# Attention of batches 1 to 3 placed between the matmuls of two feed-forward layers that run together on 512-token blocks

## What was changed

Attention of batch 0 runs alone, as before. Then the work goes in units: block 0 layer one, block 0 layer two, block 1 layer one, and so on, with four blocks of 512 tokens and a last one of 256. A unit has 36 slots: 24 of 12 matmuls (gate or value of one tile), then 12 down products. After each slot's matmuls TensorE gets a piece of attention, one head in 8 slots, so that batches 1, 2 and 3 lie in blocks 0, 1 and 2. `x_t` is a ring of 1152 tokens; layer one's result goes straight from PSUM into the split operand `xs` of layer two. All 12 hidden tiles of a unit stay in `u_all`; the sigmoid is made from Tanh. In the mixed part the scores have two PSUM banks and the transposes one (before three and two). The norm of the next block is computed in the last slots of layer two. All loops are unrolled.

```diff
-    T = 384
-    BLOCKS = TOKENS // T
+    T = 512
+    BLOCKS = (TOKENS + T - 1) // T
+    RING = 2 * S
...
-        x_t = sb(ctx, "x_t", [P, KT, TOKENS])
+        x_t = sb("x_t", [P, KT, RING])
+        xs = sb("xs", [P, 2, KT, T], F32R)
+        u_all = sb("u_all", [P, FT, T])
...
+        def s_bank(n, u):
+            return (n * USES + u) % 3 if n <= FIRST else 4 + u % 2
+        def pt_bank(n, i):
+            return (6, 3)[(n * TILES + i) % 2] if n < FIRST else 6
...
+        def act_rms(act, blk):
+            n = block_tokens(blk)
+            act.wait_ge(ss_ready, blk + 1)
...
+            nc.scalar.activation(rinv[:, 0:n], psum[:, SS_BANK, 0:n], ACT.Sqrt, bias=eps_col[:, :], scale=1.0 / DM
+                                 ).then_inc(rms_done, 1)
+        def dve_prep(dve, blk, c):
...
+            for o, r, w in pieces(blk):
+                mul = nc.vector.scalar_tensor_tensor(out=x[:, o:o + w], in0=x_t[:, c, r:r + w], scalar=g_col[:, c:c + 1],
+                                                     in1=rinv[:, o:o + w], op0=ALU.mult, op1=ALU.mult)
...
+            nc.vector.tensor_copy(xs[:, HI, c, 0:n], x[:, 0:n]).then_inc(prep_hi, 1)
...
+            nc.vector.tensor_tensor(xs[:, LO, c, 0:n], x[:, 0:n], xs[:, HI, c, 0:n].bitcast(FP32), ALU.subtract
+                                    ).then_inc(prep_done, 1)
...
+        def pe_gate_val(pe, w, f, a):
+            blk, m = divmod(w, 2)
+            i, n, bank = w * FT + f, block_tokens(blk), 2 * (f % 2) + a
...
+            for c in range(KT):
+                if f == 0 and a == 0:
+                    if m == 0:
+                        pe.wait_ge(prep_done, blk * KT + c + 1)
+                    else:
+                        pe.wait_ge(y_lo_done, blk * KT + c + 1)
+                for j, (ww, xx) in enumerate(PASSES):
+                    mm = nc.tensor.matmul(psum[:, bank, 0:n], gv_sp[i % 2][:, ww, a, c, :], xs[:, xx, c, 0:n],
+                                          start=c == 0 and j == 0, stop=c == KT - 1 and j == 2)
+            mm.then_inc(v_ready if a else g_ready, 1)
...
+        def pe_down(pe, w, f):
...
+            pe.wait_ge(wo_lo_done, i + 1)
+            pe.wait_ge(u_lo_done, i + 1)
...
+        def act_y_hi(act, w, c):
+            n = block_tokens(w // 2)
+            act.wait_ge(y_ready, y_before(w) + c + 1)
+            nc.scalar.activation(xs[:, HI, c, 0:n], psum[:, c, 0:n], ACT.Copy).then_inc(y_hi_done, 1)
...
+        STEP = 8
+        def att_at(w, slot):
+            blk, m = divmod(w, 2)
+            t = m * SLOTS + slot
+            if blk + 1 >= B or t >= H * STEP:
+                return None, t
+            return (blk + 1) * H + t // STEP, t % STEP
...
+        @block.vector
...
+                    if has_s and 1 <= j <= 6:
+                        dve_z(dve, m, j - 1)
+                    f, i = slot // 2, w * FT
+                    if slot < SLOTS_A:
+                        if slot % 2 == 0 and f:
+                            dve_u(dve, w, f - 1)
+                        if slot % 2 == 1:
+                            dve_silu(dve, w, f)
+                    else:
+                        f = slot - SLOTS_A
+                        if f == 0:
+                            dve_u(dve, w, FT - 1)
+                        if f + 1 < FT:
+                            dve_wo(dve, i + f + 1)
+                            dve_u_lo(dve, w, f + 1)
+                    if att:
...
+                        if slot in (29, 32) and w + 1 < UNITS:
+                            dve_gv(dve, i + FT + (slot - 29) // 3)
+                        if layer == 1 and blk + 1 < BLOCKS:
+                            if slot == 31:
+                                dve_rinv(dve, blk + 1)
+                            if slot >= 32:
+                                dve_prep(dve, blk + 1, slot - 32)
...
+        @block.tensor
...
+            for w in range(UNITS):
+                blk, layer = divmod(w, 2)
+                for slot in range(SLOTS):
+                    if slot < SLOTS_A:
+                        pe_gate_val(pe, w, slot // 2, slot % 2)
+                    else:
+                        pe_down(pe, w, slot - SLOTS_A)
+                    n, j = att_at(w, slot)
+                    if n is not None:
+                        if j < USES and n + 1 < HEADS:
+                            pe_scores(pe, n + 1, j)
+                        if j == 0:
+                            pe_pt(pe, n, 0)
+                        if j == 1:
+                            pe_pt(pe, n, 1)
+                        if j == 2:
+                            pe_pv(pe, n, 0)
+                        if j == 3:
+                            pe_pt(pe, n, 2)
+                        if j == 4:
+                            pe_pt(pe, n, 3)
+                        if j == 5:
+                            pe_pt(pe, n, 4)
+                        if j == 6 and qkt_of(n):
+                            pe_qkt(pe, qkt_of(n), (n + 1) % 2)
+                        if j == 7:
+                            pe_pv(pe, n, 1)
+                            if n % 2 == 0 and qkt_of(n):
+                                pe_qkt(pe, qkt_of(n), 2)
+                    if slot == 30 and layer == 1 and blk + 1 < BLOCKS:
+                        pe_ss(pe, blk + 1)
```

More of the change, by code:

```diff
@@ L104, in attention_moe_program @@
         qkt_lo = sem("qkt_lo")
[L105 removed]
+        pads_zeroed = sem("pads_zeroed")
         v_hi = sem("v_hi")
@@ L156, in load_gv @@
[L156 to L172, removed]
+        HI, LO = 0, 1
@@ new lines, in qkt_bank, with probs, y_before, y_parts @@
+        def qkt_bank(p, u):
+            if p < 2:
+                return FIRST_QKT_BANKS[u]
+            return 5 if p >= 6 and u == 2 else 4
+        SS_BANK = 7
+        def probs(n):
+            return (probs01 + probs23)[n % 4] if n < FIRST else probs01[n % 2]
+        def y_before(w):
+            return sum(4 if u % 2 == 0 else block_tokens(u // 2) // P for u in range(w))
+        def y_parts(w):
+            return y_before(w + 1) - y_before(w)
+        def copied_before(blk):
+            return sum(block_tokens(b) // P for b in range(blk))
@@ new lines, in qkt_copies @@
+        def qkt_copies(p, u):
+            par, bank, both = p % 2, psum[:, qkt_bank(p, u), :], []
+            cols = slice(0, FULL * P) if u < 2 else slice(FULL * P, S)
+            w = cols.stop - cols.start
+            if u != 1:
+                for hh in range(2):
+                    part = slice(hh * D, hh * D + D)
+                    both.append((bank[part, 0:w], q_t[par][part, 0, hh, cols], q_t[par][part, 1, hh, cols]))
+            if u != 0:
+                o = 0 if u == 1 else w
+                both.append((bank[:, o:o + w], k_t[par][:, 0, cols], k_t[par][:, 1, cols]))
+            return both
@@ new lines, in pool_norm, with pe_pt @@
+        def pool_norm(pool, n):
+            pool.wait_ge(den_done, n + 1)
+            for i in range(TILES):
+                r, o = rows(i), P_OFF[i]
+                part = probs(n)[0:r, o:o + width(i)]
+                nc.gpsimd.tensor_scalar(part, part, rden[n % 4][0:r, i:i + 1], 1.0, ALU.mult, ALU.mult).then_inc(norm_done, 1)
+        def pe_pt(pe, n, i):
+            r, at = rows(i), n * TILES + i
+            bank = psum[:, pt_bank(n, i), :]
+            pe.wait_ge(norm_done, at + 1)
+            if at == 0:
+                pe.wait_ge(qkt_lo, 6)
+            elif n < FIRST:
+                if at > 1:
+                    pe.wait_ge(pt_lo_done, at - 1)
+            else:
+                pe.wait_ge(pt_lo_done, at)
+            for kb in range(i + 1):
+                o = P_OFF[i] + kb * P
+                mm = nc.tensor.transpose(bank[:, kb * r:(kb + 1) * r], probs(n)[0:r, o:o + P], ident[0:r, 0:r])
+            mm.then_inc(pt_ready, 1)
@@ new lines, in pt_views, with act_pt @@
+        def pt_views(n, i):
+            r, g = rows(i), int(i >= CUT)
+            src = psum[:, pt_bank(n, i), 0:(i + 1) * r]
+            if g == 0:
+                return src, [x[:, i * P:i * P + (i + 1) * P] for x in pt_a]
+            q0 = (i - CUT) * P
+            return src.rearrange("p (k c) -> p k c", c=r), [x[:, 0:i + 1, q0:q0 + r] for x in pt_b]
+        def act_pt(act, n, i):
+            src, (hi, _) = pt_views(n, i)
+            act.wait_ge(pt_ready, n * TILES + i + 1)
+            if n and i == 0:
+                act.wait_ge(pv_done, 2 * n - 1)
+            if n and i == CUT:
+                act.wait_ge(pv_done, 2 * n)
+            nc.scalar.activation(hi, src, ACT.Copy).then_inc(pt_hi_done, 1)
@@ L175, in pool_sq @@
-            apart(pool)
-            dst = sq_sum[:, bass.ds(tok, S)]
+            pool.wait_ge(sq_made, p - p // KT)
             nc.gpsimd.tensor_tensor(dst, dst, sq[:, :], ALU.add).then_inc(sq_added, 1)
[L179 to L190, removed]
@@ new lines, in qkt_of, with _ @@
+        def qkt_of(n):
+            p = (n + 1) // 2 + 1
+            return p if 6 <= p < PAIRS else None
```

(138 more changed lines are left out.)

1194 lines of the change are left out of this document (542 added, 652 removed).

## The computation

```python
# attention: q, k, v (4, 8, 576, 64), s (4, 8, 576), all fp32
scores = q @ k.T / sqrt(64)
cum = np.cumsum(np.maximum(s, 0.0), axis=-1)
bias = -(cum[:, :, :, None] - cum[:, :, None, :])
scores = np.where(causal, -1000000000.0, scores + np.minimum(bias, 0.0))
attn = softmax(scores)                       # max subtracted, sum + 1e-09
x = (attn @ v).transpose(0, 2, 1, 3).reshape(2304, 512)
# layer one: w_gate, w_val (512, 1536), w_out (1536, 512)
xn = x / rms(x) * rms_g
x = (silu(xn @ w_gate) * (xn @ w_val)) @ w_out
# layer two: the same without the norm, weights of its own
out = (silu(x @ w2_gate) * (x @ w2_val)) @ w2_out
```

## Baseline

| what | value |
|---|---|
| time, median of 3 runs | 1209.83 us |
| time of the profiled execution, by its span | 1209.7 us |
| PE busy | 1165.0 us (96%) |
| DVE busy | 810.3 us (67%) |
| ACT busy | 611.2 us (51%) |
| POOL busy | 159.1 us (13%) |
| granted TensorE clock, mean | 0.987 |
| chain that ended last | PE 74% |
| HBM traffic | 117 GB/s over the span |

### Its profile

One profiled execution on the slowest core, in us unless ns is written; L12 is line 12 of the kernel. 1 busy time (PEld: TensorE's weight loads), 2 busy tenths in 40 slices (PEclk: granted clock), 3 DMA queues, 4 the chain that ended last, 5 costly groups with the idle time before them and its releaser, 6 DMA issues.

```text
span 1209.7 us, 22115 instructions
## 1 busy us (share of the span) xinstructions
PE 1165.0 (96%) x6868; PEld 1095.3 (91%) x6868; DVE 810.3 (67%) x1608; ACT 611.2 (51%) x1221; POOL 159.1 (13%) x220
## 2 busy tenths in 40 slices
PE   4999999997999999999999999999999999999997
PEld 3787888875999999999999999999999999999997
DVE  6897989985757567585675656656566565565553
ACT  4897989984434344444444433434434444443432
POOL 3455656563000000000000000000000000000000
PEclk9998999996999999999999999999999999999999
DMA  7333333300434444434444444445444454444442
GB/s 184 99 99 85 88 86 94 92 20 18 130 116 119 131 126 134 130 104 139 121 131 130 129 131 123 120 123 157 131 127 145 122 152 130 130 146 127 145 130 62
DMA packets 238851, 142.35 MB, mean 118 GB/s; under 512 B 66448, under 2 KB 213904, under 8 KB 238800
## 3 DMA queue, kind: packets, MB, share of 16 engines
q1 hardware_dynamic: 235776, 135.78, 39.9%
q10 hardware_dynamic: 3024, 5.97, 1.4%
HBM read 136.91 MB, written 4.79 MB: 117 GB/s over the span
## 4 chain that ended last, share of the span: by engine, by line
PE 74%; DVE 1%; ACT 0%; issue 0%; POOLq 0%; POOL 0%; DVEq 0%
PE psum L741 49%; PE psum L776 24%; PE psum L183 0%; DVE rinv L194 0%; DVE gv_sp L702 0%; POOLq L675 0%; DVE u_raw L753 0%; DVE silu L751 0%; ACT u_sp L757 0%; ACT out_sb L786 0%; DVE x_n L723 0%; POOL sq L173 0%; ACT sig L747 0%; DVE xs L728 0%; DVE u_sp L761 0%
## 5 line engine op out<-in xcount | busy, mean ns | idle before, releaser
L741 PE MATMUL psum<-xs,gv_sp 128*128 128x384 f32 x3456 | 625.2, 335 | 1.0 <-DVE gv_sp L702 1.0
L741 PEld LDWEIGHTS psum<-xs,gv_sp 128*128 128x128 f32 x3456 | 604.5, 188 | 8.4 <-issue 1.4
L747 ACT ACTIVATE sig<-psum 128x384 f32<-128x384 f32 x144 | 70.9, 492 | 329.7 <-PE psum L741 329.6
L702 DVE TENSOR_TENSOR gv_sp<-raw_gv,gv_sp 128x1024 fp32r<-128x1024 f32 x144 | 176.7, 1227 | 61.5 <-ACT gv_sp L695 60.9
L751 DVE TENSOR_TENSOR silu<-psum,sig 128x384 f32<-128x384 f32 x144 | 80.0, 556 | 185.3 <-ACT sig L747 185.1
L757 ACT ACTIVATE u_sp<-u_raw 128x384 fp32r<-128x384 f32 x144 | 75.7, 526 | 192.1 <-DVE u_raw L753 192.1
L776 PE MATMUL psum<-wo_sp,u_sp 128*128 128x512 f32 x648 | 161.6, 393 | 0.8 <-DVE u_sp L761 0.8
L776 PE MATMUL psum<-u_sp,wo_sp 128*128 128x384 f32 x864 | 161.3, 334 | 0.0
L695 ACT ACTIVATE gv_sp<-raw_gv 128x1024 fp32r<-128x1024 f32 x144 | 151.2, 1051 | 5.2 <-issue 2.1
L776 PEld LDWEIGHTS psum<-u_sp,wo_sp 128*128 128x128 f32 x864 | 150.8, 188 | 0.0
L776 PEld LDWEIGHTS psum<-wo_sp,u_sp 128*128 128x128 f32 x648 | 120.5, 188 | 23.2 <-DVE u_sp L761 1.3
(11 more groups left out here) (77 smaller groups left out, 942.7 us busy)
## 6 DMA issues: line engine op xcount, KB each, us to landing
raw_gv<-in_moe_w_gate SPq DMA_DIRECT2D x144, 256.0 KB, 3.1
raw_gv<-in_moe_w_val SPq DMA_DIRECT2D x144, 256.0 KB, 3.6
raw_wo<-in_moe_w_out SPq DMA_DIRECT2D x144, 256.0 KB, 2.7
cum_bc<-cum_scratch SPq DMA_DIRECT2D x28, 288.0 KB, 3.3
out<-out_sb ACTq DMA_DIRECT2D x6, 768.0 KB, 3.6
q_raw<-in_q SPq DMA_DIRECT2D x32, 128.0 KB, 2.3
k_raw<-in_k SPq DMA_DIRECT2D x32, 128.0 KB, 2.3
v_raw<-in_v SPq DMA_DIRECT2D x32, 128.0 KB, 2.3
```

The lines of the kernel that those rows point to most:

```text
L702: nc.vector.tensor_tensor(gv_sp[par][:, LO, :, :, :].rearrange(flat), raw_gv[par][:, :, :, :].rearrange(flat), gv_sp[par][:, HI, :, :, :]. ...
L741: mm = nc.tensor.matmul(psum[:, gv_bank(par) + a, 0:T], gv_sp[par][:, w, a, c, :], xs[tb][:, x, c, :], start=(c == 0 and (w, x) == PASSES[ ...
```

## Measured

Change in run time: +3.2%.

The changed kernel takes 1249.1 us (median of 4 runs, 1246.9 to 1251.0) against 1209.8: ratio 1.032, interval 1.0305 to 1.0334. It is slower by 39 us, and outside the range of the prediction.

A forecast was written before the change was run, and what follows sets the result against it. TensorE alone was taken to bound the feed-forward stage; 1209.8 - 21 (heads) + 15 (borders) + 6 (last block) + 3 (first preparation) - 2 (streamed output) = about 1211 us, leaned to 1207, range 1184 to 1230 us.

The forecast's parts named there:

- the faster side: Whole kernel against the one before: faster 0.47, within 0.2% 0.11, slower 0.42.
- 174 and 232 ns, the same per column, so 902 us stay.: Feed-forward stage: matmuls of 384 and 512 columns both cost 0.453 ns a column, so both layers stay 902 us.
- 6.9 to 7.3 us of TensorE a head, 171 us for 24.: Attention heads between long matmuls: 24 cost 171 us instead of 192, a gain of about 21 us.
- The lean to 6.5 us: Attention heads: may cost nearer 6.5 us by columns alone, so the forecast leaned from about 1211 to 1207 us.
- VectorE is overloaded in the last slots of layer two, 3 to 5 us at each border, 15 us.: Layer two's last slots: some 18 us of VectorE work in 14 us delays the down product at four borders, 15 us.
- The last block's 256 columns: 6 us more.: Last block: 1.4 us a slot, while loads and splits stay as long, costs 6 us more.
- The first block's longer preparation adds 3 us, the streamed output saves 2.: Kernel's first block and output: longer preparation costs 3 us, streaming the output saves 2 us.
- one transpose bank and two score banks: Mixed heads' slots: TensorE waits 0.5 us in each for banks, another 12 us, about 1221 us; no separate chance given.
- the sum of 1211 us: Whole kernel: 1209.8 - 21 + 15 + 6 + 3 - 2 = about 1211 us, before leaning to 1207.

The follow-up runs named there:

- all of the repairs below: Kernel with everything mended, with ScalarE's queue and two steps of VectorE's reordered: 1198.9 us; the same without attention of batches 1 to 3: 1018.6 us.
- everything mended: Changed kernel with GpSimd's work moved, last blocks 384 and 384, four output-weight buffers, border preparation split between ScalarE and VectorE, root table loaded early: 1213.5 us.

## Afterwards

### Why the prediction was wrong

It forecast 1207 us, between 1184 and 1230, with the faster side slightly ahead; the kernel took 1249.1. The main cause is two losses that the sum had at nothing or at a fraction. GpSimd's work, mixed in beside VectorE's, held up the operands of the down product and pulled the clock down: with the squares left out the kernel took 1227.1 us, 22 us less. And the last block of 256 tokens took 129.0 us where its share by the rate of a full block is 98.1. Against them stood little to win. TensorE was 95% busy in the attention stage; set between long matmuls, with nothing in the way, a head still costs it 7.5 us against 8.0 there, a gain of 12 us for 24 heads. In the changed kernel as built they cost 204 us, 12 us more than before (it takes 1045.1 us without them), and the feed-forward part lost 27 us on top.

Step by step:

- **"174 and 232 ns, the same per column, so 902 us stay."** Off in the favourable direction. Layer one alone, 512 columns wide, ran at 227 ns a matmul: 53 ns more than at 384 for 128 columns, 0.41 ns a column, which leaves some 15 ns that do not shrink with the columns. Nine such units would be 883 us. These 19 us did not show in the total, because the last block and the borders lost more.
- **"6.9 to 7.3 us of TensorE a head, 171 us for 24."** Mis-sized: 180 us, measured as the difference of two kernels with and without these heads, 1198.9 and 1018.6 us, both with all of the repairs below. The lean to 6.5 us was wrong. Small matmuls cost more than their columns, and mixing costs a little itself: 12 matmuls of 512 columns between pieces of attention took 2.83 us instead of 12 x 227 ns, 0.1 us more, which over 192 such slots is an estimated 20 us.
- **GpSimd was left out of the sum.** This is the step that failed, an overlap taken to be free. GpSimd's squares and its part of v now run beside VectorE's splits that feed the down product. A split of 0.68 us took 2.46 us beside them, TensorE waited 2.66 or 3.14 us at five places, and at three of these the clock was granted at half for a while. With this work moved away from the down slots, and nothing left out, the kernel took 1222.6 us: 26.5 us less. Before the change GpSimd worked only in the attention stage, and the feed-forward stage had VectorE for itself.
- **"VectorE is overloaded in the last slots of layer two, 3 to 5 us at each border, 15 us."** The size was right: with root and reciprocal made cheap the kernel took 1232.9 us, 16 us less. The reason was only half right. It is a chain in the queues: a table load of 1.28 us, the root of 0.70, the reciprocal of 3.35, all ahead of the next split. The order counts beside the amount of work: with everything mended, turning the order in ScalarE's queue and of two steps in VectorE's, for the same work, took the kernel from 1213.5 to 1198.9 us.
- **"The last block's 256 columns: 6 us more."** The second step that failed, mis-sized more than fourfold: 31 us more than the rate gives, 27.5 without the 3.4 us behind the last matmul, an end that the kernel before has too. 17 us are in the down products: the slots hold 1.4 us of matmuls, but a buffer of output weights needs load, ScalarE and VectorE in turn, 4.1 us for two slots. 10 us are in gate and value, where a matmul of 256 columns takes 122 ns, some 8 more than half of one of 512, and short waits for the weights come on top. Four load buffers won 10 us, blocks of 384 and 384 won 12. I had estimated each wait singly and not the round of a two-buffer ring.
- **"The first block's longer preparation adds 3 us, the streamed output saves 2."** Near: from the last matmul of attention to the first of the feed-forward stage the traces have 13.0 us after 8.0, and from the last matmul to the end 3.4 after 5.5.
- **The strongest way to slower, "one transpose bank and two score banks", did not occur:** behind 108 us no transpose waited.

The parts: +12 us for the heads (204 against 192). For the feed-forward part -19 for the faster rate, +27.5 for the last block, +5 for the first block's preparation and -2 for the end, which leaves 16 us for the block borders, by subtraction; 39 in all. The 12 us of the heads are a gain of 12 with a loss of 24, which is what GpSimd's work and the clock behind it cost (22 and 26.5 us by the two runs that took it away). Set beside the sum of 1211 us: heads 33 us worse, 9 of them for the price of a head; last block 21.5 worse; first block and borders 3 worse; rate 19 better.

Still open: why the clock fell at some of the waits and not at others as long; and the 0.1 us by which 12 matmuls between pieces of attention exceed 12 x 227 ns, which was not traced to a cause.

### What to carry to other kernels

An engine that is 95% busy gives little when its stages are mixed: price the filling by a run without it, here 7.5 us against 8.0 a head in the attention stage alone. Mixing puts work of all engines side by side, so check pairs that never ran together; move GpSimd's operations to slots where VectorE has slack, and keep in-order queues free of steps that wait for a late engine. A block too narrow for its weight tiles costs by the round of its buffer ring, and by the part of each matmul that does not shrink, not by its columns.

### What the hardware showed that was not expected

- A VectorE subtraction with two SBUF inputs of 128x512 took 1.53 to 2.98 us instead of 0.68 beside two-input operations of GpSimd, and 1.15 us beside one-input ones of 576 columns; operations of VectorE with a PSUM input kept their time. GpSimd was held up too: its addition of 576 columns took 1.42 us beside VectorE operations that read PSUM, and 1.73 to 2.30 us beside the two-input ones.
- Waits of TensorE of 2.5 to 3.1 us came in four of eight cases with a granted clock of 0.50 to 0.92 over 5 us windows, at two of them from before the wait's end; in others, as at 236.85 and 356.95 us, with none. What decides this was not found.
- A matmul of 512 columns took 227 ns in a run of equal ones and 232 ns in the kernel before in groups of nine; one of 384 took 174 ns, one of 256 122 ns.
